# One loop over the tiles of the first mixture, with a row of numbers for each tile

## The diff under test

The two nested loops of each engine become one loop over the tiles. For every tile VectorE writes a row of five numbers: where y goes, where x two tiles on lies, the number of the run, whether the tile is its run's first, and whether the next tile starts a new run. ScalarE and VectorE load the whole row for each tile, TensorE one number of it. ScalarE copies y in place of VectorE. w2 is loaded in two halves, each once its part of the buffer has been split. Of w2's four pieces, two are cut and split at the start of the first tile; on ScalarE the third follows h's first transposed copy and the fourth its second activation. The copy of the next x and its subtraction come after h's second transposed copy. The table of runs shrinks from six rows to two.

```diff
...
             sp.wait_ge(table_ready, 1)
-            n_runs = sp.value_load(table[0:1, 4, 0:1], min_val=1, max_val=E)
+            n_runs = sp.value_load(table[0:1, 1, 0:1], min_val=1, max_val=E)
             with sp.If(n_runs > 1):
                 with sp.Fori(1, n_runs) as r:
                     expert = sp.value_load(table[0:1, 0, bass.ds(r, 1)], min_val=0, max_val=E - 1)
                     sp.wait_ge(w1_split, r * WCH)
                     sp.dma_start(w1_raw[:].unsqueeze(1),
                                  w1[bass.ds(expert, 1)].rearrange("e (c p) f -> p e c f", p=P)).then_inc(w1_in, 16)
+                    sp.wait_ge(w2_split, r * WCH - WCH // 2)
+                    sp.dma_start(w2_raw[:, 0:FH].unsqueeze(1),
+                                 w2[bass.ds(expert, 1), 0:HALF].rearrange("e (c p) d -> p e c d", p=P)).then_inc(w2_early, 16)
                     sp.wait_ge(w2_split, r * WCH)
-                    sp.dma_start(w2_raw[:].unsqueeze(1),
-                                 w2[bass.ds(expert, 1)].rearrange("e (c p) d -> p e c d", p=P)).then_inc(w2_in, 16)
+                    sp.dma_start(w2_raw[:, FH:FCH].unsqueeze(1),
+                                 w2[bass.ds(expert, 1), HALF:F].rearrange("e (c p) d -> p e c d", p=P)).then_inc(w2_in, 16)
 
             sp.wait_ge(meta_scattered, 16 * NT)
...
                 a.copy(ht_hi[:, FH * half:FH * (half + 1), :].rearrange("p f t -> p (f t)"), bank[2 + half][:])\
                  .then_inc(ht_hi_kept, 1)
 
-            def load_x(j):
-                at = act.value_load(x_at[0:1, bass.ds(j + 1, 1)], min_val=0, max_val=E * ROWS - P)
+            def load_x(at):
                 act.dma_start(x_tile[:], xb[bass.ds(at, P), :]).then_inc(xt_in, 16)
 
             def keep_x2(j, at):
                 act.wait_ge(y_flipped, j)
                 act.wait_ge(table_ready, 1)
                 a.copy(x2T_hi[:, :, bass.ds(at, P)], bank[6][:].rearrange("p (c t) -> p c t", c=DC)).then_inc(x2_hi_kept, 1)
+
+            def keep_y(j):
+                act.wait_ge(y_done, j + 1)
+                a.copy(y_tile[:], bank[5][:]).then_inc(y_kept, 1)
+
+            def row_of(j):
+                _, vals = nc.values_load_multi_w_load_instructions(
+                    tile_row[0:1, bass.ds(j, 1), :].rearrange("p j c -> p (j c)"), engines=[mybir.EngineType.Activation],
+                    skip_runtime_bounds_check_because="rows are clamped before the cast and counted by the shapes")
+                return vals
 
             keep_xt(0)
...
+            keep_y(0)
             keep_xt(1)
             keep_h(1, 0)
...
-            load_x(3)
-            n_runs = act.value_load(table[0:1, 4, 0:1], min_val=1, max_val=E)
-            n_tiles = act.value_load(table[0:1, 4, 1:2], min_val=EARLY + 1, max_val=MAXT)
-            with act.Fori(0, n_runs) as r:
-                t0 = act.value_load(table[0:1, 1, bass.ds(r, 1)], min_val=EARLY, max_val=MAXT - 1)
-                t1 = act.value_load(table[0:1, 2, bass.ds(r, 1)], min_val=EARLY + 1, max_val=MAXT)
-                split_at = act.value_load(table[0:1, 3, bass.ds(r, 1)], min_val=0, max_val=2 * MAXT)
-                w2_at = act.value_load(table[0:1, 5, bass.ds(r, 1)], min_val=0, max_val=MAXT)
-                with act.Fori(t0, t1) as j:
-                    before_at = act.value_load(tile_at[0:1, bass.ds(j, 1)], min_val=0, max_val=N)
-                    keep_h(j, 0)
-                    keep_x2(j, before_at)
-                    keep_ht(j, 0)
-                    with act.If(j < w2_at + 1):
-                        act.wait_ge(w2_in, r * 16 + 16)
-                        for c in range(WCH // 2):
-                            cut_w2(c)
-                    keep_h(j, 1)
-                    keep_xt(j + 1)
-                    with act.If(j < w2_at + 1):
-                        for c in range(WCH // 2, WCH):
-                            cut_w2(c)
-
-                    load_x(j + 2)
-                    keep_ht(j, 1)
-                    with act.If(split_at < j + 1):
-                        act.wait_ge(w1_in, r * 16 + 32)
-                        act.wait_ge(h_done, j * NHALF + 2)
-                        for c in range(WCH):
-                            cut_w1(c)
+            load_x(act.value_load(x_at[0:1, 4:5], min_val=0, max_val=E * ROWS - P))
+            n_tiles = act.value_load(table[0:1, 1, 1:2], min_val=EARLY + 1, max_val=MAXT)
+            keep_y(1)
+            with act.Fori(EARLY, n_tiles) as j:
+                at, x_next, r, is_new, changes = row_of(j)
+                with act.If(is_new > 0):
+                    act.wait_ge(w2_early, r * 16 + 16)
+                    cut_w2(0)
+                    cut_w2(1)
+                keep_h(j, 0)
+                keep_x2(j, at.with_bounds(min_val=0, max_val=N))
+                keep_ht(j, 0)
+                with act.If(is_new > 0):
+                    act.wait_ge(w2_in, r * 16 + 16)
+                    cut_w2(2)
+                keep_h(j, 1)
+                with act.If(is_new > 0):
+                    cut_w2(3)
+                keep_ht(j, 1)
+                keep_xt(j + 1)
+                load_x(x_next.with_bounds(min_val=0, max_val=E * ROWS - P))
+                with act.If(changes > 0):
+                    act.wait_ge(w1_in, r * 16 + 32)
+                    act.wait_ge(h_done, j * NHALF + 2)
+                    for c in range(WCH):
+                        cut_w1(c)
+                keep_y(j)
+
             def keep_plain(n, j):
                 s, i, k = PLAIN_ORDER[j]
...
+            act.wait_ge(xt_kept, n_tiles + 1)
             for j in range(1, len(PLAIN_ORDER)):
                 keep_plain(0, j)
...
-                step(w.tensor_tensor(run_tmp[:], run_is[:].unsqueeze(1).to_broadcast([P, 3, E, E]),
-                                     by_expert[:].unsqueeze(2).to_broadcast([P, 3, E, E]), ALU.mult))
+                step(w.tensor_tensor(run_tmp[:], run_is[:], by_expert[:, 0, :].unsqueeze(1).to_broadcast([P, E, E]), ALU.mult))
                 w.reduce_sum(totals[:, 0:1], active[:], axis=AX.X).then_inc(vstep, 1)
                 st.next()
                 w.reduce_max(totals[:, 1:2], by_expert[:, 2, :], axis=AX.X).then_inc(vstep, 1)
                 st.next()
                 step(w.memset(runs_f[:], 1.0))
-                step(w.reduce_sum(runs_f[:, 0:3, :], run_tmp[:], axis=AX.X))
-                w.tensor_scalar(is_last[:], runs_f[:, 2, :], totals[:, 1:2], float(MAXT), ALU.is_ge, ALU.mult)\
-                 .then_inc(vstep, 1)
-                st.next()
-                w.scalar_tensor_tensor(out=runs_f[:, 5, :], in0=run_no[:], scalar=1.5, in1=runs_f[:, 1, :],
-                                       op0=ALU.is_gt, op1=ALU.mult).then_inc(vstep, 1)
-                st.next()
-                step(w.tensor_copy(runs_f[:, 4, 0:2], totals[:]))
-                step(w.scalar_tensor_tensor(out=runs_f[:, 3, :], in0=runs_f[:, 2, :], scalar=-1.0, in1=is_last[:],
-                                            op0=ALU.add, op1=ALU.add))
+                w.reduce_sum(runs_f[:, 0, :], run_tmp[:], axis=AX.X).then_inc(vstep, 1)
+                st.next()
+                step(w.tensor_copy(runs_f[:, 1, 0:2], totals[:]))
                 w.tensor_copy(table[:], runs_f[:]).then_inc(vstep, 1)
                 st.next()
...
                 step(w.tensor_tensor(tile_end[:], tile_end[:], pad[:].unsqueeze(1).to_broadcast([P, JT, E]), ALU.mult))
-                step(w.reduce_sum(tile_has[:], tile_in[:], axis=AX.X))
+                w.reduce_sum(tile_has[:], tile_in[:], axis=AX.X).then_inc(vstep, 1)
+                st.next()
+                tile_which = t_prod[:].rearrange("p a b c -> p (a b c)")[:, 0:JT * E].rearrange("p (j e) -> p j e", e=E)
+                step(w.tensor_tensor(tile_which, tile_in[:], off[:, 1, :].unsqueeze(1).to_broadcast([P, JT, E]), ALU.mult))
+                w.reduce_sum(tile_run[:], tile_which, axis=AX.X).then_inc(vstep, 1)
+                st.next()
                 step(w.tensor_tensor(tile_in[:], tile_in[:], move[:].unsqueeze(1).to_broadcast([P, JT, E]), ALU.mult))
                 step(w.reduce_sum(tile_pad[:], tile_end[:], axis=AX.X))
                 step(w.reduce_sum(tile_tmp[:], tile_in[:], axis=AX.X))
@@ -1074,6 +1087,16 @@
                 step(w.tensor_tensor(x_at_f[:], tile_at_f[:], tile_has[:], ALU.mult))
                 step(w.tensor_tensor(x_at_f[:], x_at_f[:], tile_tmp[:], ALU.subtract))
                 step(w.tensor_scalar(x_at[:], x_at_f[:], 0.0, float(E * ROWS - P), ALU.max, ALU.min))
+                for col, ins in ((0, w.tensor_copy(rows_f[:, :, 0], tile_at_f[:, 0:MAXT])),
+                                 (1, w.tensor_copy(rows_f[:, :, 1], x_at[:, 3:MAXT + 3])),
+                                 (2, w.tensor_copy(rows_f[:, :, 2], tile_run[:, 1:MAXT + 1])),
+                                 (3, w.tensor_tensor(rows_f[:, :, 3], tile_run[:, 1:MAXT + 1], tile_run[:, 0:MAXT], ALU.subtract)),
```

(80 more changed lines are left out.)

## The program it belongs to

```python
# x: (1152, 512); first mixture: w1 (8, 512, 1024), w2 (8, 1024, 512)
e_idx = np.argmax(x @ w_gate + modality_bias[modality_id], axis=1)
for e in range(E):
    mask = e_idx == e
    if not mask.any():
        continue
    h = np.maximum(x[mask] @ w1[e], 0.0)
    out[mask] = gate_w[mask, None] * (h @ w2[e])
# second mixture, on the result: 4 experts of the same shapes
for e in range(E):
    h = np.maximum(x @ w1[e], 0.0)
    out += p[:, e:e + 1] * (h @ w2[e])
```

## Where the time went without the edit

| What | Before |
|---|---|
| Median of 3 runs | 631.76 us (630.3 to 633.0) |
| Profiled execution, its own time | 631.74 us |
| Span of the profile | 630.0 us |
| TensorE matmul busy | 604.2 us (96%) |
| TensorE weight load busy | 528.4 us (84%) |
| VectorE busy | 357.7 us (57%) |
| ScalarE busy | 206.9 us (33%) |
| GpSimd busy | 298.9 us (47%) |
| x by w1, h by w2 in the chain that ended last (lines 1371, 1383) | 9%, 6% |

### Its profile

How to read it: one execution, slowest core, us unless ns; L and a number is a source line. 1 busy time by engine, 2 the same in 40 slices (tenths; PEclk the granted TensorE clock), 3 DMA queues, 4 the chain that set the end, 5 groups by cost and what they waited for, 6 DMA issues and landing times.

```text
span 630.0 us, 10561 instructions
## 1 busy us (share of the span) xinstructions
PE 604.2 (96%) x3607; PEld 528.4 (84%) x3608; DVE 357.7 (57%) x732; ACT 206.9 (33%) x528; POOL 298.9 (47%) x279
## 2 busy tenths in 40 slices
PE   4999988999999999999999999999999999999996
PEld 4888866886666888998998998998998898898894
DVE  4878587227888323487545545545545545555653
ACT  2875432236776223141221221231231231231230
POOL 6535210270000002917999658459549548547005
PEclk9999599999999999999999999999999999999999
DMA  9913735645874000100111121111110011020003
GB/s 223 250 8 130 271 115 195 238 140 155 296 280 153 18 17 18 68 0 28 66 65 66 47 68 34 34 68 33 33 67 33 33 67 33 33 67 0 0 0 150
DMA packets 27107, 56.68 MB, mean 90 GB/s; under 512 B 6856, under 2 KB 9544, under 8 KB 27080
## 3 DMA queue, kind: packets, MB, share of 16 engines
q1 hardware_dynamic: 18648, 31.93, 16.1%
q0 software_dynamic: 6848, 21.52, 10.0%
q10 hardware_dynamic: 1584, 2.88, 1.5%
HBM read 48.97 MB, written 7.36 MB: 89 GB/s over the span
## 4 chain that ended last, share of the span: by engine, by line
PE 85%; DVE 6%; issue 4%; POOL 2%; ACT 2%; DMA 1%; SPq 0%; DVEq 0%; ACTq 0%; POOLq 0%
PE bank L1480 29%; PE bank L1451 29%; PE bank L1371 9%; PE bank L1383 6%; PE bank L1296 3%; PE bank L1333 1%; PE bank L1361 1%; PE bank L1259 1%; POOL out L579 1%; DVE w_lo L980 1%; DVE w_lo L873 1%; PE bank L1306 1%; DMA kT<-in_kT 1%; PE bank L1254 1%; PE bank L1291 1%
## 5 line engine op out<-in xcount | busy, mean ns | idle before, releaser
L1165 DVE SCALAR_TENSOR_TENSOR acc<-bank,meta_s,acc 128x512 f32<-128x512 f32 x135 | 100.9, 749 | 62.1 <-PE bank L1480 62.1
L1480 PE MATMUL bank<-u_hi,h_hi 128*128 128x512 f32 x288 | 112.3, 390 | 0.0
L1480 PE MATMUL bank<-u_lo,h_hi 128*128 128x512 f32 x288 | 112.1, 389 | 0.0
L1480 PE MATMUL bank<-u_hi,h_lo 128*128 128x512 f32 x288 | 112.0, 389 | 0.0
L1212 DVE SCALAR_TENSOR_TENSOR h_lo<-bank,h_hi 128x288 fp32r<-128x288 f32 x112 | 51.0, 455 | 44.3 <-ACT h_hi L742 22.5
L1451 PE MATMUL bank<-x2T_hi,u_hi 128*128 128x288 f32 x232 | 68.4, 295 | 0.0
L1451 PE MATMUL bank<-x2T_lo,u_hi 128*128 128x288 f32 x232 | 68.4, 295 | 0.0
L1451 PE MATMUL bank<-x2T_hi,u_lo 128*128 128x288 f32 x232 | 68.3, 295 | 0.0
L1451 PE MATMUL bank<-t_hi,u_hi 128*128 128x288 f32 x224 | 66.2, 295 | 0.0
L1451 PE MATMUL bank<-t_lo,u_hi 128*128 128x288 f32 x224 | 66.0, 295 | 0.0
L1451 PE MATMUL bank<-t_hi,u_lo 128*128 128x288 f32 x224 | 65.9, 294 | 0.0
(11 more groups left out here) (228 smaller groups left out, 1273.8 us busy)
## 6 DMA issues: line engine op xcount, KB each, us to landing
w_raw<-in_moe_w SPq DMA_DIRECT2D x9, 2048.0 KB
u_raw<-in_moe_w POOLq DMA_DIRECT2D x16, 512.0 KB, 3.7
u_raw<-in_moe_w POOLq DMA_DIRECT2D x16, 256.0 KB, 3.1
u_raw<-in_moe_w POOLq DMA_DIRECT2D x32, 128.0 KB, 2.8
x_tile<-x_by_expert ACTq DMA_DIRECT2D x11, 256.0 KB, 2.7
x_by_expert<-zero_row SPq DMA_DIRECT2D x10, 256.0 KB, 2.2
qT<-in_qT SPq DMA_DIRECT2D x4, 576.0 KB, 8.6
kT<-in_kT SPq DMA_DIRECT2D x8, 288.0 KB, 10.5
```

The costliest lines, as they stand in the source:

```text
L1165: w.scalar_tensor_tensor(out=acc[:, t, :], in0=bank[Z_BANK[i]][:], scalar=meta_s[:, t, bass.ds(e + 1, 1)], in1=acc[:, t, :], op0=ALU.mult, ...
L1480: last = t_.matmul(bank[Z_BANK[i]][:], lhs[:, c, ts], rhs[page][:, c, :], start=c == 0 and k == 0, stop=c == 1 and k == 2)
```

## Measured

New time over old: 0.9943, so faster.

| What | Before | After |
|---|---|---|
| Median of 20 runs | 630.73 us (628.56 to 634.48) | 627.35 us (624.72 to 631.95) |
| Ratio after to before | | 0.9943, 95% interval 0.9923 to 0.9963 |
| Profiled execution, span | 630.0 us | 624.8 us |
| TensorE matmul busy | 604.2 us | 600.3 us |
| VectorE busy | 357.7 us | 350.5 us |

A forecast was written before the change was run, and what follows sets the result against it. TensorE sets the first mixture's time except at changes of expert, where four cost about 10 us, all the change can win. Terms -3.3 + 0.8 + 1.0 = -1.5 us gave 630 us, range 624.5 to 635.

The forecast's parts named there:

- all three terms of the sum: Whole kernel: -3.3 us at changes of expert, +0.8 us for the table, +1.0 us for TensorE's register loads.
- The sum at the changes of expert: First mixture, tiles around a change of expert: period near 14.3 us for 15.26, 3.3 us won in all.
- w2's wait: New expert's first tile: TensorE's waits for w2's cutting and splitting, 0.58 and 0.69 us, go; about 1.2 us in four tiles.
- the wait for w1: Tile after the new expert's first: TensorE's wait for w1's four pieces, 4.62 us on VectorE, stays.
- The delay of w1's chain: At a change of expert: x's copy and remainder ahead of w1's cuts start the chain 0.5 to 0.8 us later.
- The register load on TensorE: TensorE, each of ten tiles instead of two at each change: one load costs 0.1 us, 1 us in all.
- the way to 636 us: If TensorE's register load drains it, 1 us each, six further tiles add 6 us; the kernel ends near 636 us.
- 1.43 us of idle time: TensorE before the next run's first weight load: empty though w1's first piece was ready; 1 us possibly the register load.
- The table: Making the table: eight more small VectorE operations, about three fewer, where TensorE already waited 1.4 us; 0 to 1.5 us.
- Loading w2 in halves: w2's transfers at a change of expert: the earlier half of w2 fits them; no size given.

The follow-up runs named there:

- changed kernel with bounds: The changed kernel, with each engine also asserting in every tile that the run's number is from 0 to 7; ratio to the kernel before 0.9949 (0.9924 to 0.9974).
- the fastest version: Changed kernel with bounds plus x ahead of h's second copy, w1 in halves, w1's first piece early, ScalarE's row load ahead of y's wait; ratio 0.9868.

## Looking back

### Why the prediction was right

The forecast was 630 us, a gain of 1.5 us on the 631.76 us known then, with 624.5 to 635 us as its range. Measured were 627.35 us and a ratio of 0.9943, a gain of 2.3 to 4.9 us. The time is within the range and on the forecast side. The range is wide beside the gain: it would have held for no change at all. The likeliest outcome was said to be within 0.5%, with 0.47; the ratio lies at 0.6% faster, for which 0.34 was given, and the interval reaches to both sides of that border. The gain was put too small because all three terms of the sum were too unfavourable to the change, by 0.8, 1.0 and about 1 us.

**The main cause.** The change is faster because the first two of w2's four pieces are cut and split at the start of the new expert's tile, before TensorE needs them. With these cuts put back late and all else kept, the kernel took 1.0018 of the time before (0.9992 to 1.0045). With this part alone in the old nested loops it took 0.9911 (0.9888 to 0.9935). Copying y on VectorE again left the periods between two changes at 14.12 to 14.15 us, and the nested loops with this part alone had 13.91 to 14.38 us, so neither the move of y nor the single loop earns anything there.

**The sum at the changes of expert: right.** The prediction said that w2's wait of 1.2 us in four tiles goes and that the wait for w1 stays and grows, since x's copy moves into its chain: a period of 14.3 us for 15.26, 1.2 us won in the last, 0.75 us lost in the first, 3.3 us in all. Measured: 14.13 us for the period, 1.12 us won in the last, 0.48 us lost in the first, 4.09 us in all. The delay of w1's chain was the mis-sized part. x's copy and h's start about 0.5 us apart on ScalarE, and that 0.5 us is the whole delay where it shows, in the first change. With x put ahead of h again that change took 13.66 us, as before. In the other three the prediction left about a quarter of a us of it; measured is none. VectorE had already begun w1's splits 2.08 us behind h's last copy in the kernel before, held up by w2's, and begins them 2.06 us behind it now.

**The register load on TensorE: charged 1.0 us, measured nothing.** The prediction charged 0.1 us for each of ten tiles, 1.0 us. Plain tiles took 12.79 to 12.82 us before and 12.81 to 12.82 us after, so one load a tile is free, and the way to 636 us, 1 us for each of six plain tiles, falls. Five loads a tile cost 0.23 to 0.35 us in four of five such tiles, so the load is hidden up to a point and not free by nature.

The prediction had read 1.43 us of idle time before a new run's first weight load, with w1's first piece ready earlier. That reading was right, though the profile names VectorE's splits as what ended the wait. In the kernel before the four splits took 4.62 us from 160.04 us on, so the first was done near 161.2 us, and the weight load came at 162.63. In the changed kernel the first was done near 159.5 us and the load came at 159.61; the waits now lie ahead of the three later pieces, 0.54 to 0.61 us each. So most of the 1.43 us came with the entry of the old inner loop; which of its steps took it isn't shown. It was worth nothing between two changes, since w1's last piece ends the wait in both kernels: TensorE still waited 0.18 us for that piece before the change. Once, at the first entry, no w1 was waited for, and there idle time did go. The waits of the kernel before, 88 to 114 us:

```profile
PE bank L1383 <- DVE ht_lo L986: 0.9, 1, 0.9
PE bank L1371 <- issue: 0.8, 1, 0.8
```

**The table: right size, but cancelled.** The prediction charged 0 to 1.5 us, 0.8 in the sum, for the longer making of the table. TensorE's wait for ht_lo behind it did grow by 0.8 us, from 0.9 to 1.7 us, and made twice the rows made it 3.2 us. In the same tile 0.8 us of idle time at the loop's entry, shown as issue, are gone. The tile came out 0.27 us shorter, 14.82 for 15.09 us; in later versions with one loop and the full clock it took 14.97 to 15.11 us, so 0 to 0.3 us is what can be said.

The sum by measured terms is -4.09 - 0.27 = -4.4 us, within the interval of the ratio. The prediction had -3.3 + 0.8 + 1.0. No run shows its 0.1 us for a load, and it never put a price on the loop entry that vanished.

**Loading w2 in halves** was said to fit its transfers. It does, but isn't what earns the gain: with both halves requested only after all of the old w2 was split, the periods stayed at 14.13 us, although ScalarE then waited 0.6 to 1.2 us for the transfer. The Trainium skill, Perfetto Trace Analysis, section DMA Optimizations, says that splitting transfers may let some start sooner. Here the first half did start sooner, 2.4 in place of 7.4 us behind the request for w1, with no gain in time for w2. For w1, once x was ahead again, it took the two longer periods from 13.90 to 13.65 us. Whether w2 needs its halves in that faster version wasn't tried.

### What to carry to other kernels

At a change of weights, write down for each engine when its piece of the work is ready and when it is needed, and move the pieces that TensorE waits for into the slack at the tile's start. Here w2's first two pieces gave 4 us, and x's copy, w1's load in halves, w1's first piece and the load of the row gave another 4 us in the profiled periods. An operation put ahead of such a chain costs its issue distance, 0.48 us for x's copy, unless another engine is late in the chain by as much. Price a loop that is taken away as well as one that is added, and load a tile's numbers ahead of the engine's wait, not behind it.

### What the runs showed of the hardware

In these runs a register load cost little where the engine still had work queued, and more behind a wait. On TensorE one a tile cost nothing and five cost 0.23 to 0.35 us in four of five plain tiles, but at the entry of the loop, 2 us behind a wait for the table, five left 1.36 us idle. On ScalarE five in a row behind a wait for y left 1.28 us idle, with the loop's turn among them, and ahead of the wait none. In the changed kernel they stand behind the same wait, but y was long done when ScalarE came to it, and there the cut follows at once: y's copy at 161.03 us, 0.59 us long, the cut at 161.62. The Trainium skill, TensorE: Matmul & The Clock Gate, section Architectural detail, gives TensorE a queue of 64 and ScalarE one of 8 in strict order. The trace agrees as far as TensorE hides a load behind queued matmuls; no run here shows the depths.

The granted clock fell in some executions in the stretch after the tile before the loop, where TensorE idles for the table. In the changed kernel with bounds it was 0.89 from 103 to 112 us, with that tile at 16.67 us; in the kernel that makes the rows twice 0.83 from 110 to 120 us; with five loads on TensorE 0.81 from 103 to 112 us, with the tile at 17.58 us; in the changed kernel and in the fastest version 1.00 with the same idle time of 1.7 us, and a tile of 14.82 and 15.11 us. Means between 0.5 and 1 are stretches partly at 1.2 and partly at 2.4 GHz: in the kernel with bounds the clock was 0.50 to 0.52, the lower level, from 110 to 113 us and 1.00 up to 110 and from 114 us on. The windows of the kernel with bounds and of the one that makes the rows twice:

```profile
103.00:112.00 9.00, 7.32 (x30) 5.18 (x29) 6.69 (x31) 1.18 (x2) 0.92 (x1) 0.89 0.36 108
```

```profile
110.00:120.00 10.00, 9.11 (x37) 7.31 (x38) 3.70 (x13) 2.28 (x4) 1.91 (x2) 0.83 0.84 301
```

TensorE had waited 1.7 us and 3.2 us just before. With the same 1.7 us the tile took 1.7 us more than at the full clock, 16.67 for 14.98 us. What decides between the two cases with 1.7 us stays open. Whether a table made later, off this path, would win its 1.7 us back wasn't tried.
